# Gated linear recurrence and two feed-forward layers: layer two in three groups of 512 tokens

**Profile.** One profiled execution on the slowest core, in us unless ns is written; L12 is line 12 of the kernel. 1 busy time (PEld: TensorE's weight loads), 2 busy tenths in 40 slices (PEclk: granted clock), 3 DMA queues, 4 the chain that ended last, 5 costly groups with the idle time before them and its releaser, 6 DMA issues.

```text
span 412.5 us, 10076 instructions
## 1 busy us (share of the span) xinstructions
PE 406.8 (99%) x3883; PEld 385.9 (94%) x3883; DVE 259.5 (63%) x534; ACT 278.0 (67%) x481; POOL 163.0 (40%) x130
## 2 busy tenths in 40 slices
PE   8998999999999999999999999999999999999997
PEld 5798999999999999999999999999989988998896
DVE  6687877695687759536366667866564465455460
ACT  5987557246426624622475798979779778887991
POOL 4478605223330422332078046550452254155243
PEclk9999999999999999999999999999999999999999
DMA  6994710440170049000422400000000000010001
GB/s 210 291 306 134 166 50 3 114 154 0 52 188 25 1 112 289 15 3 2 143 75 66 119 10 2 2 32 2 0 33 1 2 0 0 2 64 2 1 2 64
DMA packets 15827, 28.21 MB, mean 68 GB/s; under 512 B 2544, under 2 KB 8432, under 8 KB 15792
## 3 DMA queue, kind: packets, MB, share of 16 engines
q1 hardware_dynamic: 15404, 26.74, 21.9%
q10 hardware_dynamic: 388, 0.99, 0.7%
HBM read 25.73 MB, written 2.00 MB: 67 GB/s over the span
## 4 chain that ended last, share of the span: by engine, by line
PE 86%; ACT 6%; issue 3%; DVE 2%; POOL 1%; DMA 1%; ACTq 0%; DVEq 0%; POOLq 0%
PE bank L1240 41%; PE bank L1248 27%; PE bank L1493 10%; PE bank L1168 2%; PE bank L1183 2%; PE bank L1199 1%; ACT decay L546 1%; POOL act_lo L507 1%; PE bank L1209 1%; DMA qs<-q_t 1%; PE bank L1215 1%; PE bank L1469 1%; ACT soft L710 1%; ACT act_hi L725 0%; DVE top L807 0%
## 5 line engine op out<-in xcount | busy, mean ns | idle before, releaser
L507 POOL TENSOR_TENSOR act_lo<-hid,act_hi 128x512 fp32r<-128x512 f32 x48 | 66.0, 1407 | 96.4 <-ACT act_hi L725 96.4
L1240 PE MATMUL bank<-x_lo,wi_hi 128*128 128x256 f32 x330 | 88.6, 283 | 0.0
L1248 PE MATMUL bank<-wo_hi,act_hi 128*128 128x320 f32 x256 | 79.6, 311 | 1.0 <-DVE act_lo L231 1.0
L1248 PE MATMUL bank<-wo_hi,act_lo 128*128 128x320 f32 x256 | 79.1, 309 | 0.0
L1248 PE MATMUL bank<-wo_lo,act_hi 128*128 128x320 f32 x256 | 79.1, 309 | 0.0
L231 POOL TENSOR_TENSOR act_lo<-act,act_hi 128x512 fp32r<-128x512 f32 x28 | 36.2, 1293 | 102.7 <-ACT act_hi L573 102.7
L1240 PE MATMUL bank<-x_hi,wi_hi 128*128 128x256 f32 x220 | 64.5, 293 | 0.0
L1240 PEld LDWEIGHTS bank<-x_lo,wi_hi 128*128 128x128 f32 x330 | 63.1, 191 | 0.0
L1240 PE MATMUL bank<-x_hi,wi_lo 128*128 128x256 f32 x220 | 62.2, 283 | 0.0
L918 DVE TENSOR_TENSOR act<-bank,act 128x512 f32<-128x512 f32 x48 | 33.1, 690 | 44.0 <-ACT act L567 43.4
L567 ACT ACTIVATE act<-bank 128x512 f32<-128x512 f32 x48 | 28.7, 597 | 41.4 <-PE bank L1240 39.1
(11 more groups left out here) (154 smaller groups left out, 934.1 us busy)
## 6 DMA issues: line engine op xcount, KB each, us to landing
stage<-w_out SPq DMA_DIRECT2D x8, 640.0 KB, 4.6
decay<-neg_top_rows SPq DMA_DIRECT2D x8, 512.0 KB, 3.7
stage<-w_in SPq DMA_DIRECT2D x6, 512.0 KB, 6.9
ks<-k_t SPq DMA_DIRECT2D x12, 160.0 KB
kt<-k_tok SPq DMA_DIRECT2D x6, 320.0 KB, 6.9
out<-out_sb SPq DMA_DIRECT2D x12, 160.0 KB, 1.9
v<-v_tok SPq DMA_DIRECT2D x5, 328.0 KB, 6.3
qs<-q_t SPq DMA_DIRECT2D x10, 160.0 KB
```

The lines of the kernel that those rows point to most:

```text
L507: pool.tensor_tensor(act2_lo[:, half, p, :], hid[:, p, :], act2_hi[:, half, p, :], ALU.subtract).then_inc(low2, 1)
L1240: last = pe.matmul(dst, w, x, start=(n == 0), stop=(n == len(parts) - 1))
L1248: last = pe.matmul(dst[b][:, 0:DM], a[:, t], w[:, j, :], start=(first and n == 0), stop=(last_tile and n == 2))
```

**Old kernel.**

| what | value |
|---|---|
| time, median of 3 runs | 415.46 us (414.88 to 421.29) |
| profiled execution, its own time | 414.31 us |
| profiled execution, span | 412.5 us |
| TensorE busy with matmuls | 406.8 us, 99% of the span |
| TensorE weight loads (overlap the matmuls) | 385.9 us, 94% |
| ScalarE busy | 278.0 us, 67% |
| VectorE busy | 259.5 us, 63% |
| GpSimd busy | 163.0 us, 40% |
| granted TensorE clock | 1.0 |

**Task.**

```python
def _attn_ref(q, k, v, i_gate, f_gate, o_gate):      # B, H, S, D = 2, 8, 768, 40
    ...
    for t in range(S):
        m_new = np.maximum(f_gate[:, :, t] + m, i_gate[:, :, t])
        f_stab = np.exp(f_gate[:, :, t] + m - m_new)
        i_stab = np.exp(i_gate[:, :, t] - m_new)
        m = m_new
        C = f_stab[:, :, None, None] * C + i_stab[:, :, None, None] * np.einsum('bhd,bhe->bhde', vt, kt)
        n = f_stab[:, :, None] * n + i_stab[:, :, None] * kt
        h_tilde = np.einsum('bhde,bhe->bhd', C, qt)
        ...
        y[:, :, t] = o * h_tilde / denom

def reference(...):
    x = _attn_ref(...).transpose(0, 2, 1, 3).reshape(B * S, H * D)     # 1536 tokens x 320
    h = x @ w_in1                                                      # 320 x 2048
    x = (h - np.tanh(h)) @ w_out1                                      # 2048 x 320
    h = x @ w_in2
    sp = np.where(h > 20.0, h, np.log1p(np.exp(np.minimum(h, 20.0))))
    return (h * np.tanh(sp)) @ w_out2
```

**Change tried.** Layer two runs as three groups of 512 tokens. `in_of` and `out_unit` are gone; all twelve units are `in_wide` and `out_wide`. Blocks 0 to 3 are turned in the last group of layer one, after its step `k == 4`, and are split in its steps 5 to 7. Every further block is turned between the matmuls of an `out_wide`. `x2` keeps a third tile of 128 features in which the last 64 stand twice, written by `keep` with a second copy per block, and the gathering copies into `y` are gone. The high part of the third tile goes to a buffer `masked` of its own, and `wide_low` becomes two operations per block.

In group 0 the orders change: on VectorE `scan_gates(2, 0)` comes after two more residues and three low parts, and `split_top(1)` after the mixing; on ScalarE the high parts of `x` come ahead of halves of a weight split, and the split of weight unit 4 after two high parts; on TensorE two steps of `mask_rows` and `spread_rows` move and one filler matmul is gone.

Left out of the diff below are declarations, moved buffers and arguments that only follow.

```diff
@@ -58,22 +58,26 @@
...
-    x2 = place("x2", [P, 2 * G, DM], F32, at[0] - (SLOTS - 2) * 3 * 512 * 4)
-    assert 2 * G * DM <= (SLOTS - 2) * 3 * 512
+    x2 = place("x2", [P, 2 * G, 3 * P], F32, at[0] - (SLOTS - 2) * 3 * 512 * 4)
+    assert 2 * G * 3 * P <= (SLOTS - 2) * 3 * 512
...
-    x_bytes = 3 * WB * L * 4
-    wide_hi = [place("wide0_hi", [P, 3, WB * L], F32R, act_at + RING * 2048),
-               place("wide1_hi", [P, 3, WB * L], F32R, act_at - SLOTS * x_bytes)]
-    wide_lo = [place("wide0_lo", [P, 3, WB * L], F32R, act_at + 2 * RING * 2048),
-               place("wide1_lo", [P, 3, WB * L], F32R, act_at - (SLOTS - 1) * x_bytes)]
-    assert G == 6 and WB == PU and x_bytes == 3 * 512 * 4 <= RING * 2048
+    tail = mix_at + 2 * wi_size
+    wide_hi = [place("wide0_hi", [P, 2, WB * L], F32R, tail),
+               place("wide1_hi", [P, 2, WB * L], F32R, act_at + RING * 2048)]
+    wide_lo = [place("wide0_lo", [P, 3, WB * L], F32R, front_at),
+               place("wide1_lo", [P, 3, WB * L], F32R, act_at + 2 * RING * 2048)]
+    masked = place("masked", [P, NB, L], F32R, tail + 2 * WB * L * 4)
+    assert tail + 2 * WB * L * 4 + NB * L * 4 <= nc.sbuf_usable_end
+    assert G == 6 and WB == PU and x_bytes == 3 * WB * L * 4 <= RING * 2048
...
-    turn2 = bank[2:4]
+    first_turned = bank[4:8]
...
                           ALU.subtract).then_inc(last_low if p == NP - 1 else lows, 1)
+
+    def turned_in(j):
+
+        return ((), (4, 5), (6,), (7,), (8,), (9,), (10,), (11,), (), (), (), ())[j]
@@ -552,13 +552,25 @@
...
+
+        def wide_high(n, src):
+
+            w, i = n // WB % 2, n % WB
+            cols_ = slice(i * L, (i + 1) * L)
+            act_.wait_ge(y2_turned, n + 1)
+            if n >= NB:
+                act_.wait_ge(x2_ready, n + 1 - NB)
+            act_.activation(wide_hi[w][:, :, cols_], src[:, 0:2 * P].rearrange("p (t n) -> p t n", t=2),
+                            ACT.Copy).then_inc(act_link, 1)
+            act_.activation(masked[:, n % NB, :], src[:, 2 * P:3 * P], ACT.Copy,
+                            scale=low_half[:, 0:1]).then_inc(y2_high, 1)
...
 
         def keep(g):
             act_.wait_ge(outs, RING + NP * (g + 1))
-            if isinstance(g, int) and g == 0:
-                for b in range(NB):
-                    act_.activation(x2_first[:, b, :].rearrange("p (n f) -> p n f", n=2),
-                                    acc[b][:, 2 * P:DM].unsqueeze(1).to_broadcast([P, 2, REM]),
-                                    ACT.Copy).then_inc(act_link, 1)
             for b in range(NB):
-                last = act_.activation(x2[:, bass.ds(2 * g + b, 1), :].rearrange("p a n -> p (a n)"), acc[b][:, 0:DM],
-                                       ACT.Copy)
+                to = x2[:, bass.ds(2 * g + b, 1), :].rearrange("p a n -> p (a n)")
+                act_.activation(to[:, 0:DM], acc[b][:, 0:DM], ACT.Copy).then_inc(act_link, 1)
+                last = act_.activation(to[:, DM:3 * P], acc[b][:, 2 * P:DM], ACT.Copy)
             last.then_inc(kept, 1)
@@ -598,9 +606,9 @@
             tanh(0, 1)
             tanh(0, 2)
             split_high(act_, 3)
-            split_high(act_, 4)
             high_part(0, 1)
             high_part(0, 2)
+            split_high(act_, 4)
             output_gate(1)
             tanh(0, 3)
             split_high(act_, 5)
@@ -638,9 +646,9 @@
                     weights_of(n, 0)
                 if c is not None and k == NP - 1:
                     next_high(c, 1)
-                if c is None and k == 5:
-                    for b in range(NB):
-                        x_high(y2_turned, score, b, b + 1, y2_high, early_hi)
+                if c is None and k in (5, 6):
+                    for turned in range(NB * (k - 5), NB * (k - 4)):
+                        wide_high(turned, first_turned[turned])
             if n is not None:
                 for q in range(1, NQ):
...
         act_.dma_start(v1[:, :, :], v_tok[bass.ds(0, 1)].rearrange("a t h d -> (a t) h d")).then_inc(v_in, 16)
         act_.dma_start(og[:, :, :], o_tok[bass.ds(0, 1)].rearrange("a t h d -> (a t) h d")).then_inc(og_in, 16)
         weights_from_rows(0, 1)
+        weights_from_rows(0, 2)
         weights_of(0, 0)
-        weights_from_rows(0, 2)
         weights_from_rows(0, 3)
         gate_exponentials(1, 1)
         output_gate(0, NB)
         act_.wait_ge(c_dve, 1)
         for b in range(NB):
+            x_high(y_turned, acc, b, b + 1, y_high)
             split_high(act_, 0, b)
-            x_high(y_turned, acc, b, b + 1, y_high)
         weights_from_rows(1, 1)
         split_high(act_, 1)
         split_high(act_, 2)
...
-        def wide_high(n, src):
-
-            w, i = n // WB - 1, n % WB
-            cols_ = slice(i * L, (i + 1) * L)
-            act_.wait_ge(y2_turned, n + 1)
-            act_.activation(wide_hi[w][:, 0:2, cols_], src[:, 0:2 * P].rearrange("p (t n) -> p t n", t=2),
-                            ACT.Copy).then_inc(act_link, 1)
-            act_.activation(wide_hi[w][:, 2, cols_], src[:, 2 * P:3 * P], ACT.Copy,
-                            scale=low_half[:, 0:1]).then_inc(y2_high, 1)
-
-        def logs_and_tanhs(j, first=False, block_=None):
+        def logs_and_tanhs(j, first=False):
 
             for p in range(PU):
                 act_.wait_ge(clipped2, PU * j + p + 1)
                 act_.activation(soft[:, p, :], soft[:, p, :], ACT.Ln, bias=1.0).then_inc(soft2, 1)
             if first:
                 keep(G - 1)
-            if block_ is not None:
-                wide_high(block_, hidden2[0])
+            for p, n in enumerate(turned_in(j)):
+                wide_high(n, hidden2[p])
             for p in range(PU):
                 act_.wait_ge(soft2, PU * j + p + 1)
                 act_.activation(soft[:, p, :], soft[:, p, :], ACT.Tanh).then_inc(tanh2, 1)
@@ -724,43 +718,23 @@
                     act_.wait_ge(outs2, PU * j + p + 1 - 2 * PU)
                 act_.activation(act2_hi[:, half, p, :], hid[:, p, :], ACT.Copy).then_inc(high2, 1)
 
-        def finish(g):
-            act_.wait_ge(outs2, PU * 2 * (g + 1))
-            for b in range(NB):
-                act_.activation(out_sb[:, b, :], acc[b][:, 0:DM], ACT.Copy).then_inc(final_ready, 1)
+        def finish(w):
+            act_.wait_ge(stored, 16 * WB * w)
+            act_.wait_ge(outs2, PU * WB * (w + 1))
+            for i in range(WB):
+                act_.activation(out_sb[:, i, :], wide_acc[i][:, 0:DM], ACT.Copy).then_inc(final_ready, 1)
 
         exps(0, True)
         logs_and_tanhs(0, True)
         highs_of(0, 0, True)
...
-        x2_high(1)
-        exps(1)
-        logs_and_tanhs(1)
-        highs_of(1, 1, True)
-        exps(2)
-        for b in range(NB):
-            wide_high(WB + b, turn2[b])
-        logs_and_tanhs(2)
-        finish(0)
-        highs_of(2, 0)
-        exps(3)
-        for b in range(NB):
-            wide_high(WB + NB + b, turn2[b])
-        logs_and_tanhs(3)
-        highs_of(3, 1)
-        for j in range(4, 12):
+        for j in range(1, 12):
             exps(j)
-            logs_and_tanhs(j, False, WB + j if j < 8 else None)
-            if j == 4:
-                act_.wait_ge(stored, 16 * NB)
-                finish(1)
-            if j == 8:
-                act_.wait_ge(stored, 2 * 16 * NB)
-                act_.wait_ge(outs2, 8 * PU)
-                for i in range(WB):
-                    act_.activation(out_sb[:, i, :], wide_acc[i][:, 0:DM], ACT.Copy).then_inc(final_ready, 1)
-            highs_of(j, j % 2)
-        act_.wait_ge(stored, 2 * 16 * NB + 16 * WB)
+            logs_and_tanhs(j)
+            if j % PU == 0:
+                finish(j // PU - 1)
+            highs_of(j, j % 2, j == 1)
+        act_.wait_ge(stored, 2 * 16 * WB)
         for i in range(WB):
@@ -844,9 +818,9 @@
                                                 ALU.add, ALU.min)
             last.then_inc(exponents, 1 if turned is None else 2 * NQ)
 
-        def weigh_scores(c, q, banks=score):
-
-            dve.wait_ge(weights, NQ * c + q // 2 * 2 + 2)
+        def weigh_scores(c, q, banks=score, needs=None):
+
+            dve.wait_ge(weights, NQ * c + q // 2 * 2 + 2 if needs is None else needs)
@@ -906,30 +880,27 @@
                     last = dve.tensor_tensor(old, new, old, ALU.add)
             last.then_inc(state_ready, 1)
 
...
+        def wide_low(n, src):
+
+            w, i = n // WB % 2, n % WB
+            cols_ = slice(i * L, (i + 1) * L)
+            dve.wait_ge(y2_high, n + 1)
+            dve.tensor_tensor(wide_lo[w][:, 0:2, cols_], src[:, 0:2 * P].rearrange("p (t n) -> p t n", t=2),
+                              wide_hi[w][:, :, cols_], ALU.subtract).then_inc(low_begun, 1)
+            dve.tensor_tensor(wide_lo[w][:, 2, cols_], src[:, 2 * P:3 * P], masked[:, n % NB, :],
+                              ALU.subtract).then_inc(x2_ready, 1)
 
         def residue(g, p):
 
             dve.wait_ge(tanh_done, NP * g + p + 1)
```

(233 more changed lines are left out.)

38 lines of the change are left out of this document (17 added, 21 removed).

**Predicted.** TensorE, 99% busy, was taken to bound the kernel. The terms -1.6 + 0.66 + 0.8 - 1.0 - 0.2 (the last from earlier high parts) gave -1.3 us, so 414.1 us, range 411.8 to 416.2 us.

**After the run.** Run time went up by 1.6%.

The changed kernel is slower: 421.43 us (419.91 to 427.57, 6 executions) against 415.17 us, a ratio of 1.016 with a 95% interval of 1.0083 to 1.0237. A second series gave 1.0151 (1.0092 to 1.021). The forecast was 414.1 us.

The account below looks back on a forecast made before the run.

Parts of the forecast that it names:

- In group 0 the scan of the next gates no longer stands ahead of the low parts: Group 0, VectorE order: moving the gate scan behind the low parts removes TensorE's one real stall, 1.0 us.
- The strongest other side: Group 0's stall moves to score weighing or gate scan, 1 to 2 us, while turned blocks wait; 417 us, no separate chance.
- Its other half: Layer two: blocks turned between the out-projections wait for bank copies; part of the 417 us case, no size of its own.
- four in-projection units in the wide form: Layer two: four units go from 256-column matmuls (7.68 us) to 512-column ones (7.28 us), gaining 1.6 us.
- two blocks no longer turned in the gap ahead of unit 1: Layer two: blocks 2 and 3, turned earlier, no longer fill TensorE's wait for bank copies and cost 0.66 us in full.
- wait of unit 0 for the split blocks: End of layer one: the first unit needs blocks 2 and 3 split behind the last residue, a new wait of 0.8 us.
- The forecast of the mechanism in layer two: Layer two: wide units gain 1.6 us; blocks turned earlier cost 0.66 us and a new wait before the first unit 0.8 us.

**Why the prediction was wrong.**

The main cause of the loss is one line: in group 0 the gate scan of step 2 was moved behind the third low part, directly ahead of the second mixing of step 1. With that line alone put back the changed kernel went from 1.5% to 0.4% above the kernel before. The new orders of group 0 alone cost 3.7 us, the new layer two alone 0.5 us, both together 4.4 us. These three were measured with eight filler matmuls at the start instead of six, which kept TensorE from running at half pace until some 24 us, as it does in some executions.

- **The step that failed: "In group 0 the scan of the next gates no longer stands ahead of the low parts, and that takes away the one real stall, 1.0 us".** The wait for the low part did fall, from 1.0 to 0.3 us with the new orders alone. But the sum stopped there. The scan has to run before the gates of step 2 are turned, TensorE turns them into the bank that the mixing reads, and both jobs now stood in a row ahead of that one instruction. TensorE waited 3.2 us there, or 3.6 us with the whole change. The prediction priced what the scan had delayed and not what it would delay next.
- **The scan's length.** With GpSimd held back, its three long operations took 1.15 us. Beside GpSimd's weight splits they took 5.4 us. This could be read before: in the kernel before, the same scan, partly beside splits, took 4.4 us from its first operation to its last.
- **The clock behind the wait.** Behind the 3.2 us wait TensorE's granted clock was 0.84 on average over 10 us, that is 3.2 us at 1.2 instead of 2.4 GHz, which cost 1.6 us more. With the 2.4 us of longer waits that makes 4.0 us, near the 3.7 us measured for the new orders alone. The prediction counted idle time alone. The Trainium skill, "TensorE: Matmul & The Clock Gate", section "What's actually happening", says that activity releases the throttle and idling brings it back; the trace agrees, with 0.84 behind the 3.2 us wait and 1.00 behind the 1.0 us wait of the kernel before.
- **The strongest other side was the right one.** "The new order of group 0 moves the stall to the weighing of scores or to the gate scan, 1 to 2 us", for 417 us. The move of the stall to the gate scan was named and undersized, for want of the two points above, and a range up to 416.2 us held it out. Its other half did not come: no turned block waited for a bank copy.
- **Layer two: near the measured time by luck.** The forecast for it was -0.1 us, and the new layer two alone measured +0.5 us. The profiles of this kernel and of the one before (413.3 and 412.5 us of span) show larger terms that cancel:

| term | forecast, us | in the traces, us |
|---|---|---|
| four in-projection units in the wide form | -1.6 | -0.9 |
| units 8 to 11, wide already, now 7.39 instead of 7.28 | none | +0.4 |
| two blocks no longer turned in the gap ahead of unit 1 | +0.66 | +0.7 |
| wait of unit 0 for the split blocks | +0.8 | +0.7 |
| wait of unit 2 for blocks 4 and 5 | none | +1.0 |
| layer one behind group 0: the same matmuls, faster | none | -1.4 |

The turning of four blocks in one go took 1.31 us and the gap opened to a wait of 0.9 us, both as forecast. What was missed is the wait of unit 2, the smaller gain of the wide units (7.39 to 7.53 us against 7.67 to 7.74), and a gain of 0.3 us in each pass of layer one, which no run explains. Without that unforeseen gain the new layer two would have cost about 2 us. The rest of the difference between the two profiles, 0.3 us, lies in the first 61 us.

- **The forecast of the mechanism in layer two was tested by repairing it.** With blocks 0 to 3 turned a step earlier the 0.7 us wait went, and 0.5 us of it came back before unit 2, since ScalarE's exponentials for unit 0 then stood behind a 4.0 us weight load. With blocks 4 and 5 also turned in the gap in which TensorE waits for the copy, all these waits went, and the kernel was 0.3% faster than the one before (414.08 us). Part of that is the gain in layer one named above.
- **The measured median of 421.4 us against the 419.9 us that the changed kernel takes with eight filler matmuls at the start instead of six** is put down to two things that change from execution to execution: half pace at the start (427.57 us), and a long wait for q in group 0 with a second fall of the clock. The profiled execution of 422.45 us has such a wait of 2.3 us and a mean granted clock of 0.83 around it. How much each adds is not separated, and neither is shown to belong to the change: executions some 6 us longer, and single falls of the clock, occur in the kernel before too.

**What to carry to other kernels.**

When an operation is moved away from one consumer, find the next instruction that needs either it or what it now stands ahead of, and price both: here a stall of 1.0 us shrank by 0.7 us and one of 3.2 us arose. Take the operation's length from the place where it will run: beside another engine's long SBUF operations a scan of 1.15 us was 5.4 us. A long wait of TensorE can cost more than itself: the one of 3.2 us cost half as much again, and one of 2.3 us was followed by a fallen clock as well. And compare a stage that should not have changed: here layer one ran faster and hid most of what layer two lost.

**What the runs showed of the hardware.**

- VectorE's 16x128 operations with both inputs in SBUF took 1.7 to 2.0 us while GpSimd ran tensor-tensor splits of 1.8 to 1.9 us each, and 0.28 to 0.47 us with GpSimd held back. A copy within SBUF took 1.80 instead of 0.20 us. An operation that reads PSUM took 0.48 us either way.
- The mean granted clock over 10 us was 0.83 or 0.84 around or behind waits of TensorE of 3.6, 3.2, 2.3, 1.9 and 1.7 us. Behind another wait of 1.7 us (in the kernel with blocks 4 and 5 turned in the gap and all new orders but the scan) and behind the wait of 1.0 us of the kernel before it stayed at 1.00.
- The number of fillers at the start decided how often an execution took some 6 us more. With six fillers 19 of 108 executions of the kernel before took 421 us or more (one of 1015.16 us is not counted). One kernel with five had 5 of 11 executions at 419.12 us or more and the others at 413 to 418 us. With eight, 48 executions of five kernels show none of that kind: the most outlying, 420.44, 421.45 and 422.10 us, have a mean granted clock of 0.991 or 0.992, like the execution of 422.45 us with its two falls of the clock. The wait for constants that eight fillers cover was 0.2 us in the changed kernel with six and 0.6 us in the kernel with five.
- The granted clock in the profile does not show the half pace at the start: its row says 1.00 for 10 to 20 us in the execution with 99 matmuls and in the one with 150.
- 256-column matmuls of layer one followed each other in 0.117 us in kernels with the new layer two and in 0.120 us in the others, and 512-column ones in 0.231 or 0.228 us, depending on the buffers read. The difference came with buffers at other addresses; what makes it is open.
